# Key exponentials and the first key contraction one tick later in the plain head loop, and one of the last copies on VectorE

**Trace summary.** One profiled execution on the slowest core, in us unless ns is written; L12 is line 12 of the kernel. 1 busy time (PEld: TensorE's weight loads), 2 busy tenths in 40 slices (PEclk: granted clock), 3 DMA queues, 4 the chain that ended last, 5 costly groups with the idle time before them and its releaser, 6 DMA issues.

```text
span 831.7 us, 17774 instructions
## 1 busy us (share of the span) xinstructions
PE 821.2 (99%) x7628; PEld 802.1 (96%) x7628; DVE 374.0 (45%) x638; ACT 293.9 (35%) x595; POOL 104.8 (13%) x74
## 2 busy tenths in 40 slices
PE   8999999999999999999999999999999999999997
PEld 6779999999999999999999999999999999999997
DVE  5667874678546785459554421221221212212111
ACT  5566753457535574355343211112112111111111
POOL 1512631013100131004100100100100100000000
PEclk9999999999999999999999999999999999999999
DMA  6776615383234812357454112012002101101101
GB/s 120 181 186 193 201 32 167 87 294 84 82 91 130 265 43 85 144 165 267 133 172 141 37 51 64 1 39 76 1 1 79 36 1 61 54 1 39 39 1 38
DMA packets 99196, 80.75 MB, mean 97 GB/s; under 512 B 63408, under 2 KB 86832, under 8 KB 97072
## 3 DMA queue, kind: packets, MB, share of 16 engines
q1 hardware_dynamic: 98368, 79.44, 31.4%
q10 hardware_dynamic: 752, 0.20, 0.1%
HBM read 61.79 MB, written 17.83 MB: 96 GB/s over the span
## 4 chain that ended last, share of the span: by engine, by line
PE 95%; DVE 2%; issue 1%; ACT 1%; POOL 0%; ACTq 0%; DVEq 0%
PE qnb L1137 8%; PE qnb L1138 8%; PE qnb L1136 8%; PE mb L1136 7%; PE mb L1138 7%; PE mb L1137 7%; PE pjb L1138 6%; PE pjb L1136 6%; PE pjb L1137 6%; PE kvb L1143 5%; PE qnb L1143 4%; PE tpb L1136 2%; PE kvb L1138 2%; PE kvb L1137 2%; PE tpb L1137 2%; PE tpb L1138 2%
## 5 line engine op out<-in xcount | busy, mean ns | idle before, releaser
L1057 DVE SCALAR_TENSOR_TENSOR c_lo<-qnb,c_hi 128x384 fp32r<-128x384 f32 x94 | 52.4, 558 | 282.9 <-ACT c_hi L829 282.9
L829 ACT ACTIVATE c_hi<-qnb 128x384 fp32r<-128x384 f32 x94 | 46.2, 492 | 294.4 <-PE qnb L1138 290.5
L1136 PE MATMUL qnb<-u_hi,w_b 128*128 128x384 f32 x384 | 129.7, 338 | 0.0
L1138 PE MATMUL qnb<-u_hi,w_b 128*128 128x384 f32 x384 | 128.4, 334 | 0.0
L1137 PE MATMUL qnb<-u_lo,w_b 128*128 128x384 f32 x384 | 128.4, 334 | 0.0
L564 POOL TENSOR_TENSOR g_lo<-cv,g_hi 128x576 fp32r<-128x576 f32 x31 | 53.9, 1740 | 244.7 <-DVE g_hi L871 237.0
L1137 PEld LDWEIGHTS qnb<-u_lo,w_b 128*128 128x128 f32 x384 | 72.2, 188 | 0.0
L1136 PEld LDWEIGHTS qnb<-u_hi,w_b 128*128 128x128 f32 x384 | 72.1, 188 | 0.0
L1138 PEld LDWEIGHTS qnb<-u_hi,w_b 128*128 128x128 f32 x384 | 72.1, 188 | 0.0
L1136 PE MATMUL mb<-x_hi,winr 128*128 128x288 f32 x224 | 68.4, 305 | 0.0
L1137 PE MATMUL mb<-x_lo,winr 128*128 128x288 f32 x224 | 66.0, 295 | 0.0
(11 more groups left out here) (280 smaller groups left out, 1832.7 us busy)
## 6 DMA issues: line engine op xcount, KB each, us to landing
winr<-wi_dram SPq DMA_DIRECT2D x24, 512.0 KB, 4.5
woutr<-wo_dram SPq DMA_DIRECT2D x11, 1024.0 KB, 5.4
stage<-in_moe_w_ch_dram SPq DMA_DIRECT2D x32, 256.0 KB, 4.0
us<-u_dram SPq DMA_DIRECT2D x6, 768.0 KB, 4.6
ua<-u_dram SPq DMA_DIRECT2D x6, 768.0 KB, 4.8
qr<-in_q_dram SPq DMA_DIRECT2D x32, 128.0 KB, 2.9
vt<-in_v_dram SPq DMA_DIRECT2D x32, 128.0 KB, 3.2
wi_dram<-winr SPq DMA_DIRECT2D x8, 512.0 KB, 3.5
```

The source lines that it names most:

```text
L829: nc.scalar.activation(c_hi[:, j % CR, :], CH[j % 2][:, 0:TW], ACT.Relu).then_inc(s_chh, 1)
L1057: nc.vector.scalar_tensor_tensor(out=c_lo[:, j % CR, :], in0=CH[j % 2][:, 0:TW], scalar=0.0, in1=c_hi[:, j % CR, :].bitcast(F32), op0=ALU. ...
L1136: mm(o, a_hi, b_hi, start=start, stop=False)
L1138: return mm(o, a_lo, b_hi, start=False, stop=stop)
```

**Old kernel.**

| what | us |
|---|---|
| median of 3 runs | 833.78 (833.08 to 834.03) |
| the profiled execution's own time | 833.51 |
| its span in the profile | 831.7 |
| TensorE matmuls busy | 821.2 (99%) |
| TensorE weight loads busy | 802.1 (96%) |
| VectorE busy | 374.0 (45%) |
| ScalarE busy | 293.9 (35%) |
| GpSimd busy | 104.8 (13%) |
| mean granted TensorE clock | 0.998 of full speed |

**Computes.**

```python
def phi(x):
    proj = np.einsum('bhsd,df->bhsf', x, w_phi)
    proj = proj - np.max(np.abs(proj), axis=-1, keepdims=True)
    return np.concatenate([np.exp(proj), np.exp(-proj)], axis=-1)
q_p, k_p = (phi(q), phi(k))                      # q, k, v: (4, 8, 576, 64), w_phi: (64, 128)
kv = np.einsum('bhsf,bhsd->bhfd', k_p, v)
z = np.sum(k_p, axis=2)
num = np.einsum('bhsf,bhfd->bhsd', q_p, kv)
den = np.einsum('bhsf,bhf->bhs', q_p, z)[..., None] + 1e-06
attn = num / den                                 # then (4, 576, 512)
...
h = relu(x @ w_in)                               # 512 to 1024
x = (h * sigmoid(conv3(h))) @ w_out              # 1024 to 512
...
u = x + (x.T @ U @ V).T                          # per batch, rank 32
out = u + relu(u @ w_ch1) @ w_ch2                # 512 to 2048 to 512
```

**Modification.** For the five plain pairs, the exponentials of K0 and K1 are made by ScalarE at ticks `5g + 2` and `5g + 3`, at the head of the tick behind the copy of what was transposed, instead of at ticks `5g + 1` and `5g + 2`. (Pair 0 had them there already.) TensorE contracts K0 at tick `5g + 3`, behind the two query contractions of the pair before, instead of first thing at tick `5g + 2`. The pairs from 5 on keep their order. At the program's end ScalarE copies two of the three token tiles of the first 384 channels, and VectorE copies the third behind its last additions.

```diff
@@ ScalarE, tick loop
-                if tick in (K0 + 2, K1 + 2):
-                    key_features(0, tick - 2)
+                for u in (K0, K1):
+                    g = here(tick, u + 2)
+                    if g is not None and g < PLAIN:
+                        key_features(g, u)
                 g, u = unit_at(tick - 1)
-                if b is None and g and u == K0:
-                    key_features(g, u)
                 if (b, m) == (0, J1):
                     act.wait_ge(s_const_rdy, 2)
...
                 g, u = unit_at(tick - 1)
-                if (b is not None or u != K0) and g is not None and u <= TL and (g or u == TL):
+                if g is not None and (u == TL or u < TL and g >= PLAIN):
                     key_features(g, u)
@@ ScalarE, the end
             act.wait_ge(s_ot, NT * NTT + CC - 1)
-            for t in range(NTT):
+            for t in range(NTT - 1):
                 copy(yl[:, t, 0:cut], OL[t][:, 0:cut]).then_inc(s_yl[0], 1)
@@ VectorE, the end
                 nc.vector.tensor_tensor(y[:, c, :], ACC[c][:, 0:TW], ua[:, c, :], ALU.add).then_inc(s_y, 1)
+
+            cut = (CC - 1) * P
+            dve.wait_ge(s_ot, NT * NTT + CC - 1)
+            copy(yl[:, NTT - 1, 0:cut], OL[NTT - 1][:, 0:cut]).then_inc(s_yl[0], 1)
@@ TensorE, tick loop
-                new = here(tick, K0 + 2)
-                if b is None and new:
-                    contract_k(new, K0)
...
                 g = here(tick, K0 + 3)
-                if g is not None and (g == 0 or mlp_at(tick - 1)[0] is not None):
+                if g is not None:
                     contract_k(g, K0)
```

**Effect.** Run time stayed within half a per cent, down by 0.14%.

The changed kernel takes 832.41 us (median of 20 runs, 831.77 to 833.44) against 833.73 us for the kernel before (832.81 to 834.33). The ratio is 0.9986 with an interval of 0.998 to 0.9992, so 1.3 us were saved, and between 0.7 and 1.7 us by the interval. The profiled execution took 832.52 us, its span is 830.7 us (before: 831.7).

The account below looks back on a forecast made before the run. The prediction took TensorE to bound both the tick loop and the program's end. Its sum was 833.8 + 0.1 (loop) - 0.3 (end) = 833.6 us, with a range of 832.8 to 834.2 us.

Parts of the forecast that it names:

- Which wait TensorE meets first: Tick loop: the first query contraction comes first in the key contraction's place, its wait ending 0.02 us later.
- One wait is traded for another: Tick loop: the key contraction's wait gives way to the first query contraction's, about +0.1 us over four periods.
- The end: Program's end: with the third copy on VectorE, the end comes 0.3 to 0.4 us earlier; 0.3 taken.
- Within 0.2%: Whole kernel: no change within 0.2% (1.67 us), chance 0.94.
- the range: Whole kernel: a time of 832.8 to 834.2 us, around the predicted 833.6 us.
- the loop's term: Tick loop: about +0.1 us over four periods.
- The way to slower: Tick loop: moved exponentials on ScalarE make TensorE wait 0.5 us more per period, giving 835.6 us; slower had chance 0.03.

**Why the prediction was wrong.**

**The main cause.** By the traces about three tenths of the gain come from the end, and the rest from a wait in the tick loop that the change removes. Before it, TensorE contracted a pair's keys and then the queries of the pair before, and at both places it came a little too early for ScalarE. The second of these waits was overlooked: the query contraction started 1.18 us behind the key contraction, where a block of as many loads is followed after 0.93 us if the next need not wait. With the key contraction behind all the query contractions, and its exponentials made in good time, only one of the two waits is left, 0.04 us longer than the first was. With the loop's edits alone the four plain periods take 40.51 us in the trace instead of 41.36, which is 0.85 us less; with the last copy alone they keep their 41.36 us, and the way from the last addition to the end takes 5.3 us instead of 5.7. Together that is about 1.25 us, and 1.32 us were measured (833.73 to 832.41 us, by the interval 0.7 to 1.7 us).

**Which wait TensorE meets first: right.** The prediction said that the first query contraction would take the key contraction's place, and would wait for exponentials that end 0.02 us later. The way from the transposes to the first contraction grew by 0.04 us, from 0.46 to 0.50. The second exponential of the queries started 0.60 us behind the first and took 0.70 us, where the sum had 0.59 and 0.69.

**"One wait is traded for another": wrong, and 0.94 of the 1.2 us that the forecast was off lie here.** It was two waits for one. The prediction gave the loop +0.1 us, for a key contraction that no longer waits and a query contraction that waits 0.02 us longer. The loop measured 4 × (0.04 - 0.25) = -0.84 us: the query contraction had had a wait of its own behind the key contraction, and the prediction put it at nothing. The row was there to be read, in the waits before the change: weight loads of the query contraction, for the queries' exponentials, 0.7 us in four times. In the timeline it is 0.17 us of idle time, as much as the 0.17 us marked "issue" in front of other blocks, but it is no fixed gap. With 0.26 us of extra matmuls put in between, the query contraction started at the same distance as before. With the contraction moved and the exponentials left where they were, TensorE waited 1.18 us longer in each period.

**The size of a wait.** The idle time of the weight loads was 0.17 us, but the wait cost 0.25. Where nothing waits, the next block's loads start while the last ones are still listed as running: 32 loads are listed with 1.01 us and followed after 0.93. A wait that ends late takes these 0.08 us of overlap away as well, and 0.17 + 0.08 = 0.25. The Trainium skill, "TensorE: Matmul & The Clock Gate", section "Step-by-step: what each phase is for", says that TensorE's queue pulls weight loads ahead of running matmuls, and that the matmuls keep their order; the trace agrees: after the change the loads of the key contraction start at 57.43, while the matmuls of the block before are listed until 57.02 + 0.64 = 57.66 us (the ends of matmuls are modelled).

**The end: right in mechanism, a little small.** The prediction took 0.3 us (of 0.3 to 0.4) for the third copy going to VectorE beside ScalarE's two, and about 0.4 were measured. The large store is issued 1.23 us behind the start of the last addition instead of 1.61, the small one 1.72 instead of 2.04.

**Within 0.2%: right; the range: too narrow at its lower edge.** The time moved by 0.14%, yet 832.41 us lies below the 832.8 us given. The range reached 0.8 us below the forecast, and the loop's term alone was 0.94 us off. That the time stayed within 0.2% (1.67 us) owes something to luck: the sum behind it had the loop a little slower, and it got 0.84 us faster.

**The way to slower did not come.** It was that the keys' exponentials, moved ahead of the tail's on ScalarE, would make TensorE wait 0.5 us more in each period. They never held it up. In the fourth period those of the first key half ended at 55.54 for a contraction at 57.43, and those of the second at 58.01 for one at 59.70.

**What stays open.** The timed runs alone do not part the two gains: the loop's edits gave a ratio of 0.9993 (0.9984 to 1.0002), the copy's 1.0 (0.9991 to 1.0009). Their medians add up to a gain of 0.35 us, against 1.32 for both together. The split rests on the traces, where the 767 us between the loop and the end are the same within 0.1 us in all kernels. Also, one stall of about 0.25 us with no releaser stands in the loop of the changed kernel's profiled execution, which is why its span is only 1.0 us shorter; the one with the loop's edits alone had none, and the one with the extra matmuls had two. What causes it was not tried.

**What to carry to other kernels.**

When an instruction is moved because of the wait in front of it, look also at what comes right behind it on the same engine: it may have a wait of its own that ends a tenth later and goes with the move. Read who released the idle time, not only how long it was; 0.17 us with a releaser's name is a wait, while the same 0.17 us marked "issue" may be a fixed gap. Price a wait by start-to-start distances against a block of the same length that doesn't wait, since the idle time listed is too small.

**What the runs showed of the hardware.**

- **A wait can cost TensorE's clock too.** With the contraction moved alone, TensorE was busy for 0.29 of 1.60 us ahead of the third period's first query contraction, and the granted clock of the next stretches was 0.51 and 0.55, the level of 1.2 GHz instead of 2.4. This stretch took 5.81 us instead of 4.30. In two of four periods the clock fell, behind idle times of 1.86 and 1.50 us of the weight loads; in the other two, behind 1.50 us each, it did not. The Trainium skill, "TensorE: Matmul & The Clock Gate", section "What's actually happening", says that the clock gate goes by how busy TensorE has been recently; that fits the fall, and 3.0 of the 6.7 us lost are its price.
- **Short stalls in the middle of a block of equal matmuls.** The changed kernel's profiled execution shows one, with 0.18 us of idle time marked "issue":

```profile
46.47 0.20 PEld L1195 LDWEIGHTS mb<-ph_raw,xq 64*64 64x64 f32 x7
46.86 0.30 PEld L1195 LDWEIGHTS mb<-ph_raw,xq 64*64 64x64 f32 x9 [0.18 <-issue]
47.33 0.42 PEld L1166 LDWEIGHTS tpb<-ident,kr 128*128 128x128 f32 x4 [0.17 <-issue]
```

  From the first of these rows to the transposes it takes 0.86 us, and 59.11 - 58.51 = 0.60 us in the period behind it. Such a stall is as large as the gain of one period, so single profiles are compared period by period and not by their spans.
- **The first 18 us are not the same in every execution.** The transposes of the first period start at 17.53, 17.70, 17.71, 17.74, 18.08 and 18.16 us in the six profiled executions, though what TensorE runs up to there is the same in all. The changed kernel and the one with its loop edits alone, which differ only at the program's end, stand at 17.74 and 18.08. The spread of 0.6 us over the six is half of what the change gave.
